# Thirteen remainders from VectorE to GpSimd, and a new order of VectorE's small work, in a fused attention and two-layer-pair kernel

## What was changed

`low1` of steps 0 to 12 of the first pair moves from VectorE to GpSimd, where it runs at the head of steps 1 to 13, with a semaphore of its own; the 59 later ones stay on VectorE. In VectorE's steps before 0 the order of a unit's small work becomes: first weight piece, attention remainder (`low_x`), queries, reciprocals; it was reciprocals, attention remainder, queries, first weight piece. In steps 4 and 8 `column_norms` moves from before `rational` to after it.

```diff
+        g1_early, g1_ready = sem("g1_early"), sem("g1_ready")
...
         def wait_g1(engine, n):
-            engine.wait_ge(g1_ready, n + 1)
+            if n < LATE - 1:
+                engine.wait_ge(g1_early, n + 1)
+            else:
+                engine.wait_ge(g1_ready, n + 2 - LATE)
...
+            def low1(n):
+                pool.wait_ge(g1_high, n + 1)
+                pool.tensor_tensor(g1[n % 2][1], d1[n % 2], g1[n % 2][0], ALU.subtract).then_inc(g1_early, 1)
+
             for s in range(FIRST, FIRST + UNITS):
+                if 1 <= s < LATE:
+                    low1(s - 1)
                 for e in range(2):
...
                         if n < 2:
                             column_norms(n)
-                    if s >= 1:
-                        low1(s - 1)
+                    if s < 0:
+                        for w, n in pieces[:1]:
+                            piece_low(w, n)
                     if s >= 0:
                         polynomial(s)
...
                     else:
-                        if s > FIRST:
-                            reciprocals()
                         if s >= FIRST + 3:
                             low_x()
                         next_queries()
-                        for w, n in pieces[:1]:
-                            piece_low(w, n)
+                        if s > FIRST:
+                            reciprocals()
                         if s == -1:
...
-                    for n in tops_at(s):
-                        if n >= 4:
-                            column_norms(n)
                     if s >= 0:
                         rational(s)
                     for n in tops_at(s):
                         if n >= 4:
+                            column_norms(n)
                             top_scales(n)
```

More of the change, by code:

```diff
@@ L311, in build @@
         g1_high, g1_used = sem("g1_high"), sem("g1_used")
-        g1_ready = sem("g1_ready")
+        g1_early, g1_ready = sem("g1_early"), sem("g1_ready")
         y_act, y_dve = sem("y_act"), sem("y_dve")
```

## The computation

```python
# attention: B, H, S, D = 4, 8, 576, 64, causal window of 128, a linear bias per head
scores = where(mask, scale * q @ k.T + bias, -1e9)
attn = softmax(scores)                      # rows, with + 1e-9 below
x = (attn @ v)                              # as 2304 tokens x 512
# first pair of layers, 512 -> 2048 -> 512
h = x @ w_in
g = (a0 + a1*h + a2*h**2 + a3*h**3) / (1 + |b0|*|h| + |b1|*h**2 + 1e-6)
y = g @ w_out
# second pair, 512 -> 2048 -> 512
h = y @ w_in2
out = where(h > 0, h, exp(min(h, 0)) - 1) @ w_out2
```

## The kernel as it stood

| | |
|---|---|
| median of 3 runs | 924.09 us (922.56 to 925.50) |
| profiled execution | 922.56 us, its span 920.8 us |
| busy PE / DVE / ACT / POOL | 883.1 / 674.9 / 576.5 / 79.3 us |
| chain that ended last | PE 83%, DVE 10%, issue 4%, ACT 2%, DMA 1% |
| GpSimd, normalisation 128x512 | 58 of both forms, mean 966 ns |
| VectorE, `low1` 128x512 | 72 of 690 ns (median) |

### Profiler output for the unedited kernel

The page is one execution under the profiler, slowest core; times in us unless marked ns, Lnnn a source line. Parts: engine busy times, 40 slices in busy tenths (PEclk is TensorE's granted clock), DMA queues, the critical chain, the costliest instruction groups (busy, mean ns, idle before and its releaser), DMA issues.

```text
span 920.8 us, 19468 instructions
## 1 busy us (share of the span) xinstructions
PE 883.1 (96%) x7420; PEld 677.9 (74%) x7420; DVE 674.9 (73%) x1466; ACT 576.5 (63%) x1127; POOL 79.3 (9%) x101
## 2 busy tenths in 40 slices
PE   6688998899999999999999999999999999999997
PEld 5477876677777777777777777777777777777664
DVE  5689889989886878787768787778677766663332
ACT  3798889777665666566656666666565655653442
POOL 0401200001010011010101010101010000000000
PEclk9999999999999999999999999999999999999999
DMA  9992531343323232323232323232313100000001
GB/s 260 285 302 81 150 93 38 87 118 105 73 66 93 53 77 56 92 57 73 70 83 57 73 59 92 59 72 59 91 52 73 49 21 1 4 12 12 1 24 23
DMA packets 159917, 72.39 MB, mean 79 GB/s; under 512 B 93840, under 2 KB 149712, under 8 KB 159824
## 3 DMA queue, kind: packets, MB, share of 16 engines
q1 hardware_dynamic: 159536, 71.14, 29.0%
q10 hardware_dynamic: 288, 0.00, 0.0%
HBM read 53.48 MB, written 17.57 MB: 77 GB/s over the span
## 4 chain that ended last, share of the span: by engine, by line
PE 83%; DVE 10%; issue 4%; ACT 2%; DMA 1%; POOL 0%; SPq 0%; DVEq 0%; ACTq 0%; POOLq 0%
PE psum L810 19%; PE psum L811 18%; PE psum L812 18%; PE psum L908 6%; PE psum L910 6%; PE psum L909 6%; PE psum L787 3%; PE psum L738 3%; DVE w_lo L1331 2%; DVE temps L1375 1%; DVE temps L1382 1%; PE psum L681 1%; ACT temps L1063 1%; DVE score L1261 1%; DVE g L1403 1%
## 5 line engine op out<-in xcount | busy, mean ns | idle before, releaser
L810 PE MATMUL psum<-g,w_hi 128*128 128x256 f16 x576 | 157.1, 273 | 4.1 <-issue 2.2
L810 PE MATMUL psum<-late,w_hi 128*128 128x256 f16 x576 | 157.0, 273 | 3.9 <-issue 3.2
L810 PE MATMUL psum<-x_hi,w_hi 128*128 128x256 f16 x576 | 158.1, 274 | 0.7 <-DVE w_lo L1331 0.7
L811 PE MATMUL psum<-x_lo,w_hi 128*128 128x256 f16 x576 | 157.6, 274 | 0.0
L812 PE MATMUL psum<-x_hi,w_lo 128*128 128x256 f16 x576 | 157.5, 273 | 0.0
L811 PE MATMUL psum<-g,w_hi 128*128 128x256 f16 x576 | 157.0, 273 | 0.0
L812 PE MATMUL psum<-g,w_lo 128*128 128x256 f16 x576 | 157.0, 273 | 0.0
L812 PE MATMUL psum<-late,w_lo 128*128 128x256 f16 x576 | 157.0, 273 | 0.0
L811 PE MATMUL psum<-late,w_hi 128*128 128x256 f16 x576 | 157.0, 273 | 0.0
L1375 DVE SCALAR_TENSOR_TENSOR temps<-temps,small 128x512 f32<-128x512 f32 x72 | 54.7, 760 | 88.2 <-ACT temps L1063 88.2
L908 PE MATMUL psum<-w_hi,late 128*128 128x512 f16 x288 | 109.2, 379 | 3.2 <-DVE final L1458 2.0
(11 more groups left out here) (152 smaller groups left out, 1786.9 us busy)
## 6 DMA issues: line engine op xcount, KB each, us to landing
prob_rows<-prob SPq DMA_DIRECT2D x49, 256.0 KB, 2.0
late<-moe_w_in SPq DMA_DIRECT2D x13, 512.0 KB, 5.7
temps<-prob_rows SPq DMA_DIRECT2D x100, 64.0 KB
probT<-prob_rows SPq DMA_DIRECT2D x96, 64.0 KB
v_in<-v SPq DMA_DIRECT2D x19, 256.0 KB, 4.8
out<-final SPq DMA_DIRECT2D x16, 256.0 KB, 2.1
late<-moe_w_out SPq DMA_DIRECT2D x7, 512.0 KB, 6.5
w_hi<-moe_w_out SPq DMA_DIRECT2D x6, 512.0 KB, 6.2
```

The costliest lines, as they stand in the source:

```text
L810: pe.matmul(out_ap, ws[0], ms[0], start=first, stop=False, skip_group_check=True)
L811: pe.matmul(out_ap, ws[0], ms[1], start=False, stop=False, skip_group_check=True)
```

## A guess before measuring

VectorE was taken to bound steps 0 to 13, with ScalarE close behind and TensorE without gaps after about 170 us. The terms -5.4 + 4.5 - 1.2 + 0.8 = -1.3 us gave 922.8 us, range 918.3 to 927.0.

## On the chip

Change in run time: +0.63%.

The changed kernel takes 930.05 us (median of 6 runs, 929.66 to 931.26), the kernel before 924.34 us in the same comparison (6 runs). The ratio is 1.0063, with a 95% interval of 1.0050 to 1.0077: 5.8 us slower. The forecast was 922.8 us and a range up to 927.0, so the change went the other way and out of the range.

What follows compares the result with a forecast made beforehand.

Steps and rivals of the forecast that it cites:

- the right stretch: Steps 0 to 13, about 50 to 169 us: the change can only pay by ending this stretch earlier.
- the right engine: VectorE sets the pace in steps 0 to 13, busy 19.40 and 19.66 of 20 us in two windows.
- relief for VectorE: Low half of the hidden product off VectorE's chain: 0.60 us in about nine of thirteen steps, 5.4 us off.
- lost beside GpSimd: In steps 0 to 13, the new GpSimd operation costs VectorE 0.5 us in each of nine steps, +4.5 us.
- the opening order: Opening steps: the x_lo remainder no longer waits 0.29 us for the reciprocals, on TensorE's path in about four steps, -1.2 us.
- the later maximum: Steps 4 and 8: the gram maximum, now behind the rational part, comes to TensorE later, +0.8 us.
- The prediction's own worst case: Every GpSimd operation meets a VectorE SBUF operation, costing 0.8 us in thirteen steps, +10.4 us: some 928.7 us.

## Afterwards

### Why the prediction was wrong

The prediction had the right stretch (before about 170 us) and the right engine, and put all three parts of its sum too low. It put moving `low1` at -0.9 us (5.4 us of relief for VectorE, 4.5 us lost beside GpSimd), the opening order at -1.2 and the later maximum at +0.8, together -1.3. Each part alone measured +2.0, +1.3 and +3.1 us. That makes 6.4 us; the whole change measured 5.8.

**The main cause.** The change is slower because each of its three parts costs time and none pays. The later maximum measured 3.1 us (1.9 to 4.3), the move of `low1` 2.0 us (1.0 to 3.1), the opening order 1.3 us (0.3 to 2.3). The intervals overlap, so their order isn't settled; that each is above zero is. The largest miss of the forecast, 2.9 us, is the move of `low1`.

**Moving `low1`: the mechanism was right, its size wrong.** The prediction said that a GpSimd operation holds VectorE up, and took 0.5 us in nine steps, 4.5 us, less than the 5.4 us of relief. The traces show the hold at 10.8 us of VectorE's busy time, 0.83 us for each of thirteen operations, against 8.9 us taken off. The rows before the change had already priced it at 0.75 and 0.85 us, and the prediction itself expected operations on SBUF there; taking 0.5 us all the same, for which it gives no reason, and only nine times, was the failing step. GpSimd starts when ScalarE's high half is done, and in twelve of the thirteen steps VectorE had an operation with two SBUF inputs running or next. The relief was about right: with eleven of thirteen remainders left out on VectorE the kernel took 919.56 us, 4.7 us less, which makes 5.5 us for thirteen at the same rate. With the measured +2.0 the hold is then worth about 7.5 us of the kernel's time (an estimate from these two runs), where 4.5 were forecast. It was also tested by itself: an additional GpSimd operation of the same size in thirteen steps, with nothing saved and nobody but GpSimd waiting, cost 9.4 us (7.1 to 11.7). With `low1` on GpSimd cut to 8 columns in eleven steps the kernel was 3.5 us faster than before, with the full one 2.0 us slower. So the length of the GpSimd operations is the cost, and not a late hand-over to TensorE. The 128x512 operation that takes 0.68 us of VectorE when it does it itself takes 0.83 us of it when GpSimd does it.

The prediction's own worst case, 928.7 us, came near the measured 930.05, but not by its terms. It put the move at 10.4 - 5.4 = +5.0 us, where +2.0 was measured, and the two reorderings at -0.4 together, where they measured +4.4. A hold of 0.8 us of VectorE's time is not 0.8 us of the kernel's in a step that TensorE sets: step 4 kept its 10.96 us with `low1` alone moved.

The Trainium skill, "SBUF — State Buffer", "Who interferes with whom", says that a VectorE instruction with two SBUF inputs contends with a GpSimd instruction that reads SBUF, and that the second to issue blocks until the first is done. The trace of the changed kernel agrees: beside a GpSimd operation begun at 61.66 us, the running remainder kept its 1.28 us, and the product behind it took 1.66 us in place of 0.69. The same section says that an instruction with at most one SBUF input, outside the two-port modes, doesn't contend. The kernel before agrees with that too: its query copy, which reads the queries from PSUM, kept 0.68 us beside a GpSimd operation of 1.04 us:

```profile
32.84 0.68 DVE L1244 TENSOR_TENSOR qT<-psum,small 128x512 f32<-128x512 f32 x1
...
32.97 1.04 POOL L601 TENSOR_TENSOR prob<-prob,small 128x512 f32<-128x512 f32 x1
```

**The later maximum: +0.8 predicted, +3.1 measured.** The prediction saw that the maximum reaches TensorE later, and gave no row for its price. Alone, the maximum moved from 91.28 to 93.40 us, behind three operations of 0.68 to 0.75 us, which were there to be added up: 2.1 us, of which about 1 us was slack before TensorE needed it. TensorE then waited 1.01 us in step 4 and 1.40 in step 8, and its next products started 1.28 us later in step 4; step 4 grew by 1.28 us and step 8 by 0.68. That is 2.0 us, within the timed interval of 1.9 to 4.3. The traced run was itself only 2.4 us slower than that of the kernel before, at the same granted clock; the timed runs that took longer had a lower one. With all three parts in, the two waits make 3.4 us. In step 4 TensorE is the last to finish (the move of `low1` alone left its 10.96 us as they were), so a wait of TensorE there isn't hidden.

**The opening order: -1.2 predicted, +1.3 measured.** The lead is there early (a kernel with the new order alone was 0.3 us ahead at 26.55 us), but TensorE then waited up to 0.9 us for weight pieces from DMA, and the reciprocals, pushed behind a weight remainder of 1.28 us, made it wait 2.3 us for GpSimd's normalisations in place of 1.3. The prediction followed only the consumer that gets its data earlier and not the one that gets it later. These waits aren't the whole answer, for others shrank and the sum before 46 us stayed (14.6 and 14.7 us). What did change is TensorE's granted clock, 0.74 from 30 to 50 us in place of 0.91, and most of the 1.3 us goes with it: at a clock of 0.994 or less over the whole run, the kernel before took 925.4 us in the mean and the one with the new order 925.7. Which of the moved pieces brings the lower clock was not tried, so the cause of this part stays open.

**The clock does not explain the other two parts.** It was 0.996 or more in thirteen runs of the kernel before, which took 923.8 us in the mean; at that clock four runs with `low1` alone moved took 925.5 us and two with the maximum alone moved 925.8. The runs at that clock are few, but both parts stay slower.

### What to carry to other kernels

Before work goes from a full VectorE to GpSimd, look at what VectorE runs at that moment. Where those are operations with two SBUF inputs, price the move at what the trace shows such a meeting to cost. Here a GpSimd subtraction of 1.16 us cost VectorE 0.89 to 0.97 us in eleven of thirteen steps, 0.83 in the mean, for 0.68 us saved. A row of the trace that shows such a hold is taken at full size when the two engines are released by the same chain in every step. When small work is reordered, follow the consumer that now gets its data later, above all a matmul that stands in front of the next step's products. And compare the granted clock, beside the waits, before a few tenths of a per cent are put down to a wait.

### What was not expected of the hardware

The turn-taking is nearly exact. In eleven of thirteen steps the VectorE operation that met the GpSimd one grew by 0.89 to 0.97 us: a product from 0.69 to 1.66, a denominator from 0.75 to 1.72, a weight remainder from 1.28 to 2.19. The other two show the limits. In one, VectorE first ran operations that read PSUM, which kept their length (0.35 us), and the denominator behind them, begun 0.48 us after GpSimd, grew by only 0.48 us. In the last, beside a query copy from PSUM and five operations of at most 128 columns, nothing grew:

```profile
117.34 0.35 DVE L1309 SCALAR_TENSOR_TENSOR x_lo<-psum,small,x_hi 128x128 f16<-128x128 f32 x1
117.61 1.23 DVE L1384 SCALAR_TENSOR_TENSOR temps<-temps,small 128x512 f32<-128x512 f32 x1
...
117.13 1.16 POOL L654 TENSOR_TENSOR g<-temps,g 128x512 f16<-128x512 f32 x1 [3.15 <-ACT g L1088]
```

It isn't one-sided: the GpSimd operations waited for VectorE as well and took 1.53 us in the mean (13 of them, 1.16 to 2.07).
